# Two output buffers in place of four behind the last product of a fused attention and feed-forward kernel

### Which function is being tuned?

```python
scores = scale * np.matmul(q, k.transpose(0, 1, 3, 2))
kth = np.partition(scores, -top_k, axis=-1)[..., -top_k:-top_k + 1]
scores = np.where(scores >= kth, scores, -1000000000.0)
scores = scores - np.max(scores, axis=-1, keepdims=True)
attn = np.exp(scores)
attn = attn / (np.sum(attn, axis=-1, keepdims=True) + 1e-09)
x = np.matmul(attn, v)                    # then (2304 tokens, 512)
h = x @ w_in                              # 512 -> 2048
x = (h * (1.0 / (1.0 + np.exp(-1.702 * h)))) @ w_out
a, b = x @ w1, x @ w2                     # 512 -> 1024
y = (a * b @ w3) @ w_out2                 # 1024 -> 1024 -> 512
```

### What does the change do?

The buffer y_out has two blocks in place of four. Block i goes to place i % 2, and the semaphores of the stores are two in place of four: each counts the stores of one place, two in a chunk. The copy of block 0 or 1 waits for all stores of its place of the chunks before, the copy of block 2 or 3 for the store of block 0 or 1 of its own chunk as well. Nothing is put in the space that is left.

```diff
-    ysb = sb("y_out", [P, KD, CHUNK], FP32, at=pinned["piece"] + 2 * WBLK * CHUNK * 2)
-    assert pinned["y_out"] + KD * CHUNK * 4 <= pinned["identity"]
+    ysb = sb("y_out", [P, 2, CHUNK], FP32, at=pinned["piece"] + 2 * WBLK * CHUNK * 2)
+    assert pinned["y_out"] + 2 * CHUNK * 4 <= pinned["identity"]
...
-    y_copied, y_stored = sem("y_copied"), [sem(f"y_stored{i}") for i in range(KD)]
+    y_copied, y_stored = sem("y_copied"), [sem("y_stored0"), sem("y_stored1")]
...
-                sp.dma_start(out_d[u.i * P:(u.i + 1) * P, bass.ds(u.c.count(CHUNK), CHUNK)], ysb[:, u.i, :]
-                             ).then_inc(y_stored[u.i], 16)
+                sp.dma_start(out_d[u.i * P:(u.i + 1) * P, bass.ds(u.c.count(CHUNK), CHUNK)], ysb[:, u.i % 2, :]
+                             ).then_inc(y_stored[u.i % 2], 16)
...
             for stored in y_stored:
-                sp.wait_ge(stored, 16 * NCHUNK)
+                sp.wait_ge(stored, 16 * NCHUNK * KD // 2)
...
-                    wait(act, y_stored[u.i], u.c.count(16))
+                    wait(act, y_stored[u.i % 2], u.c.count(16 * KD // 2, 16 * (u.i // 2)))
                     par = u.c.off % 2
-                    act.activation(ysb[:, u.i, :], src, ACT.Copy, scale=y_scale[:, par:par + 1]
+                    act.activation(ysb[:, u.i % 2, :], src, ACT.Copy, scale=y_scale[:, par:par + 1]
                                    ).then_inc(y_copied, 1)
```

### Where does the old version spend its time?

One profiled execution on the slowest core, in us unless ns is written; L12 is line 12 of the kernel. 1 busy time (PEld: TensorE's weight loads), 2 busy tenths in 40 slices (PEclk: granted clock), 3 DMA queues, 4 the chain that ended last, 5 costly groups with the idle time before them and its releaser, 6 DMA issues.

```text
span 1141.6 us, 27527 instructions
## 1 busy us (share of the span) xinstructions
PE 1055.8 (92%) x9452; PEld 754.8 (66%) x9452; DVE 876.7 (77%) x1970; ACT 686.1 (60%) x1346; POOL 566.9 (50%) x806
## 2 busy tenths in 40 slices
PE   2499888687999999999999989999999999999989
PEld 0244456465567777777777767777777777887767
DVE  5999999887798789877998699878987898422010
ACT  2358788877875567645765576647765686434112
POOL 1334678776675446543755356534753475413101
PEclk9999999787899999999999999999999999999999
DMA  9953532574454051424042232603140304032144
GB/s 295 381 210 111 166 115 69 133 209 162 150 151 115 2 144 42 136 70 116 23 113 59 73 88 78 157 21 118 41 131 1 96 19 121 12 96 93 56 141 141
DMA packets 63471, 127.14 MB, mean 111 GB/s; under 512 B 5728, under 2 KB 22624, under 8 KB 61536
## 3 DMA queue, kind: packets, MB, share of 16 engines
q1 hardware_dynamic: 63328, 125.33, 37.0%
HBM read 112.20 MB, written 13.11 MB: 110 GB/s over the span
## 4 chain that ended last, share of the span: by engine, by line
PE 69%; DVE 11%; issue 7%; POOL 6%; ACT 3%; DMA 2%; SPq 1%; DVEq 0%; POOLq 0%; ACTq 0%
PE ff_ps L702 50%; PE x_T_ps L661 7%; PE probs_T_ps L630 6%; PE scores_ps L616 5%; DVE peaks L1026 2%; DMA v_three_quarters<-v_rows_in 2%; POOL scores L1191 1%; DVE search L992 1%; POOL g_low L1227 1%; PE ff_ps L694 1%; DVE top L975 1%; DVE top L983 1%; POOL scores L1216 1%; DVE search L986 1%; DVE search L980 1%
## 5 line engine op out<-in xcount | busy, mean ns | idle before, releaser
L1191 POOL TENSOR_TENSOR scores<-scores,penalty 128x576 f32<-128x576 f32 x144 | 203.2, 1411 | 139.3 <-ACT penalty L801 134.3
L702 PE MATMUL ff_ps<-x_high,w_ring 128*128 128x288 f16 x1024 | 196.3, 288 | 3.8 <-DVE x_low L1124 3.8
L801 ACT ACTIVATE penalty<-scores,edges 128x576 f32<-128x576 f32 x144 | 110.8, 769 | 80.1 <-POOL edges L1199 79.7
L702 PE MATMUL ff_ps<-x_T_high,w_in_high 128*128 128x288 f16 x512 | 149.5, 292 | 6.7 <-DVE gate L1010 6.6
L630 PE MATMUL probs_T_ps<-identity,scores 128*128 128x128 f32 x720 | 113.3, 291 | 42.4 <-POOL scores L1216 39.7
L702 PE MATMUL ff_ps<-x_T_low,w_in_high 128*128 128x288 f16 x512 | 148.9, 291 | 0.0
L702 PE MATMUL ff_ps<-x_T_high,w_in_low 128*128 128x288 f16 x512 | 148.7, 290 | 0.0
L702 PE MATMUL ff_ps<-x_low,w_ring 128*128 128x288 f16 x512 | 147.2, 288 | 0.0
L702 PE MATMUL ff_ps<-g_high,w_out_high 128*128 128x288 f16 x512 | 147.0, 287 | 0.0
L702 PE MATMUL ff_ps<-g_low,w_out_high 128*128 128x288 f16 x512 | 146.6, 286 | 0.0
L702 PE MATMUL ff_ps<-g_high,w_out_low 128*128 128x288 f16 x512 | 146.6, 286 | 0.0
(11 more groups left out here) (90 smaller groups left out, 2184.5 us busy)
## 6 DMA issues: line engine op xcount, KB each, us to landing
w_ring<-second_weights SPq DMA_DIRECT2D x192, 256.0 KB, 2.7
queries<-q_T SPq DMA_DIRECT2D x32, 288.0 KB, 4.5
keys<-k_T SPq DMA_DIRECT2D x16, 576.0 KB, 8.5
second_weights<-piece_split SPq DMA_DIRECT2D x24, 256.0 KB, 4.4
out<-y_out SPq DMA_DIRECT2D x32, 144.0 KB, 2.8
v_rows<-v_rows_in SPq DMA_DIRECT2D x8, 512.0 KB, 4.2
w_T<-w_T_in SPq DMA_DIRECT2D x1, 4096.0 KB, 39.5
whole_weight<-w_in SPq DMA_DIRECT2D x2, 2048.0 KB, 16.5
```

Of the source, the lines that this page charges most:

```text
L702: last = nc.tensor.matmul(out, stationary[i], moving[j], start=first and n == 0, stop=last_one and n == 2)
L801: act.activation(pen[:, :], sc[:, t.ring(RING), :], ACT.Relu, bias=thr[:, r:r + 1], scale=-PENALTY).then_inc(pen_done, 1)
L1191: pool.tensor_tensor(row, row, pen[:, :], ALU.subtract).then_inc(masked_done, 1)
```

### What were the times without the change?

| | |
|---|---|
| median of 3 runs | 1145.47 us (1143.4 to 1145.49) |
| the profiled execution | 1143.4 us, span 1141.6 us |
| busy share of the span | TensorE 92%, VectorE 77%, ScalarE 60%, GpSimd 50% |
| chain that ended last, by engine | TensorE 69%, VectorE 11%, issue 7%, GpSimd 6%, ScalarE 3% |
| VectorE busy from 550 to 557 us | 7.00 us |
| ScalarE busy from 550 to 557 us | 5.28 us |
| copies to y_out | 32, 0.501 us each, first at 404.1 us, last at 1138.8 us |

### What was expected?

TensorE was taken to lead most of the chain (69% of the span), which passes through ScalarE's x_T_high and VectorE at chunk boundaries. Six boundaries (22.8 us) plus chunk 6 (about 3 us): 1145.5 + 25.8 = 1171.3 us, range 1159 to 1187 us.

### Did it help?

New time over old: 1.0173, so slower.

| | before | after |
|---|---|---|
| median | 1144.58 us (4 runs) | 1166.03 us (4 runs) |
| span of the profiled execution | 1141.6 us | 1160.8 us |
| mean granted TensorE clock | 0.973 | 0.975 |
| busy TensorE / VectorE / ScalarE | 92% / 77% / 60% | 91% / 75% / 59% |
| ScalarE idle before copies to y_out, released by a store | none | 48.5 us in 8 waits |

The changed kernel is slower by a ratio of 1.0173 (95% interval 1.0156 to 1.019). That ratio goes by all 37 executions of the changed kernel, whose median is 1164.46 us, 19.9 us above the kernel before; the four of the table alone give 21.5 us. The busy times hardly moved; idle time was added. This is the same chunk boundary as in the earlier trace rows, in the timeline of the kernel after (start us, us, what, idle before and its releaser). Block 0 was copied at 525.22 us there and at 525.03 us before, so the two can be read side by side.

The account below looks back on a forecast made before the run.

Parts of the forecast that it names:

- the copy of block 2 would be about 6.4 us late: At the chunk boundary, ScalarE's copy waits for block 0's store: start at 537.0 us in place of 530.58 us, 6.4 us late.
- the median landing of all stores, 2.8 us: Block 0's store at the boundary: issued at 534.18 us, it lands 2.8 us later, so block 2's copy starts at 537.0 us.
- x_T_high would be 4.0 us late and VectorE with it, at a cost of 3.8 us: Behind the late copy in ScalarE's order, x_T_high starts near 538.8 us, not 534.82 us; 3.8 us counted per attention boundary.
- nothing of what VectorE lost could be made up: After the boundary VectorE is busy for 7.00 of 7.00 us from 550, so it cannot make up its loss.
- six such boundaries: Six chunks have attention beside their boundary; each loses 3.8 us, 22.8 us in all.
- chunk 6, whose wait holds x_high, would lose about 3 us: Chunk 6's y blocks stand just before x_high at 1098.85 us on the chain; the wait holds it by about 3 us.
- chunk 7, the last, would lose nothing: In the tail, no weight loads precede the stores and block 3's copy comes 2.9 us after block 2's: no loss.
- The rival, that banks, score rows and penalties would take up the stall: Buffers between engines absorb the stall, TensorE never starves, time stays at 1146 us; chance of within 0.2%: 0.06.

### Why was the prediction right, and where its terms were off?

The main cause of the measured outcome: with two buffers the copy of output block 2 waits for the store of block 0, and that store is issued only after weight loads that wait for the end of block 3's matmuls. With that wait alone put into the four-buffer kernel it took 1164.03 us against 1141.59 us; with two buffers and the stores issued ahead of the loads it took 1141.96 us. Behind the blocked copy, in ScalarE's order, stands x_T_high, which VectorE needs for its next search.

**That the copy of block 2 would be about 6.4 us late: right.** At the five boundaries with attention it was 6.5, 7.3, 5.9, 6.5 and 6.1 us late, 6.5 us on average. The store was issued where it had been. The forecast took the median landing of all stores, 2.8 us; the stores of block 0 at these five took 3.1, 3.7, 2.4, 2.9 and 2.6 us in the changed kernel, 2.9 us on average. At chunk 1 (525 us) the store took 3.7 us, and the copy was 7.3 us late (12.89 us after block 0's copy, 5.55 us before). The median of the changed kernel, 2.0 us, would have misled: it mixes in the stores of blocks 2 and 3, which go out one by one behind the delayed copies and took 1.7 us in most cases. A wait for a store is to be priced by the stores that are waited for. The Trainium skill, "DMA: Bandwidth & Descriptors", section "Anatomy of one DMA — SWDGE (gpsimd) path", fits one DMA as a fixed 2.0 us, most of it the confirmation of the write, and the bytes over 436 GB/s. For the 144 KB of a store that is an estimate of 2.3 us; the stores of this trace, which SyncE issues, took 1.7 to 3.7 us, and the seven of block 0 that a copy waited for 2.4 to 3.7 us.

**That x_T_high would be 4.0 us late and VectorE with it, at a cost of 3.8 us: right in mechanism, the cost too high.** Over the five boundaries with attention x_peak was 3.75 us late on average, and the period grew by 2.89 us. The step that failed was that nothing of what VectorE lost could be made up, as it was busy throughout from 550 to 557 us: at three of the boundaries 0.5 us of the lateness was gone by the next period, and 1.05 us at the first. At chunk 1 x_T_low was 4.54 us late at the boundary (10 us after block 0's copy), 4.07 us late 15 us further on, and 4.0 us late from then to the end of the period, so the slack lay ahead of the busy stretch that had been looked at. At chunk 2 the difference was 1.7 us, and that VectorE did not make up: before the change TensorE ran at half its clock for 3.3 us of this period, and after the change it did not (last section). Without chunk 2 the periods grew by 3.26 us on average, for 3.9 us late. With two buffers and ScalarE's copies moved behind x_T_high, x_peak was on time and 3.9 us of the 14.5 us were left. With three buffers the penalty, ScalarE's operation ahead of x_T_high, was on time and x_peak 2.53 us late, and 8.4 us were left. So the path goes through x_T_high and VectorE.

**That there are six such boundaries: wrong, there are five.** That the sixth cost about what was forecast is luck. At chunk 5 (1010 us) the last attention tile is nearly done and no search is left for VectorE: its x_peak came on time, 3.39 us after block 0's copy before and after. The cost there was 4.43 us in place of 3.8 us, by another way: TensorE waited for the PSUM bank of block 2. The timeline of the kernel after:

```profile
1030.63 0.89 ACT L853 ACTIVATE y_out<-ff_ps,y_scale 128x288 f32<-128x288 f32 x2 [7.60 <-DMA out<-y_out]
1031.19 0.30 PE L702 MATMUL ff_ps<-x_T_high,w_in_high 128*128 128x288 f16 x1 [2.59 <-ACT y_out L853]
```

2.6 us of the 4.4 us are this wait; the other 1.8 us are told in the last section.

**That chunk 6, whose wait holds x_high, would lose about 3 us: right.** The first matmul of chunk 7's a block began 13.05 us after block 0's copy in place of 9.85 us, 3.2 us later, as ScalarE's x_high stood behind the two blocked copies. The period grew by 2.8 us; the 0.4 us between came back by the clock (last section).

**That chunk 7, the last, would lose nothing: right.** From its block 0's copy to the end of the span took 8.6 us before and after; no load stands ahead of its stores.

The terms forecast 25.8 us. The periods of the profiled executions grew by 14.5 + 4.4 + 2.8 = 21.7 us; the medians of four differ by 21.5 us, and the median of all 37 executions of the changed kernel lies 19.9 us above. The sum was 4 to 6 us too high, almost all of it at the five boundaries, where 3.8 us each had been counted (19 us) and 14.5 us were measured. The rival, that banks, score rows and penalties would take up the stall, holds for the penalty, as far as the runs show: 6.5 us late on average with two buffers and on time with three, it left no mark on the periods, which in both kernels grew by 0.9 us less than x_peak was late. It does not hold for x_T_high, which had no buffer between it and VectorE's next search.

### What carries over to other kernels?

Before a buffer is made scarcer, find out when its release is issued, not only how long it takes: here the landing of a store (3.0 us on average) was harmless, and the loads ahead of it in SyncE's program, tied to matmuls of a later block, made the loss. The wait of a copy is priced by what stands behind it in the same engine's order: the same wait cost 14.5 us at five boundaries ahead of x_T_high and 3.9 us behind it. Moving the stores ahead of the loads makes two buffers as good as four (ratio 1.0003, 0.9988 to 1.0018).

### What did the runs show of the hardware?

After the 2.6 us wait at chunk 5 TensorE came back at full pace and fell to half shortly afterwards. Stretches of the kernel after, TensorE alone: us, busy, instructions, granted clock, DMA share, GB/s.

```profile
1027.00:1029.00 2.00, 1.60 (x14) 1.00 0.67 163
1029.00:1031.00 2.00, 0.00 (x0) 1.00 0.61 216
1031.00:1033.00 2.00, 1.81 (x11) 0.71 0.42 148
1033.00:1035.00 2.00, 2.00 (x10) 0.50 0.00 0
1035.00:1037.00 2.00, 2.00 (x17) 0.94 0.00 0
```

The granted clock is 1.00 (2.4 GHz) over the pause, and 0.50 (1.2 GHz) in the stretch from 1033 us, when the matmuls already follow one another again. In the timeline they start at 1031.19 us, 0.12 us apart; from 1031.8 to 1035.1 us they are 0.24 us apart. On the chain the 24 matmuls behind the pause took 4.78 us; at 0.124 us each, as before it, they take 3.0 us. That is the other 1.8 us of chunk 5: a wait of 2.6 us cost 4.4 us. With three buffers TensorE waited 0.98 us there, the granted clock stayed at 1.00 over the stretch from 1007 to 1040 us, and the period grew by 1.15 us. The Trainium skill, "TensorE: Matmul & The Clock Gate", section "Part 1: The HAM clock gate", says that a clock gate halves TensorE's clock after idleness and opens it by activity; the trace agrees on the two levels, and shows that the half-speed stretch can fall on the work behind the pause.

The clock also explains chunk 6: its period grew by 2.82 us with two buffers and by 3.80 us with three, though the first matmul of a was 3.2 us late with two and 2.8 us with three. Here TensorE pauses in every kernel, 3.79 us before the change, 6.98 us with two buffers and 6.56 us with three. By the spacing of the matmuls, those behind the pause ran at half pace for 3.4 us before, for 2.6 us with two buffers (to 1123.9 us, of matmuls that start at 1121.31 us) and for 5.4 us with three (granted clock 0.50 in all of 1111 to 1117 us). Half of each is lost, so two buffers got 0.4 us back and three lost 1.0 us more: 3.2 - 0.4 and 2.8 + 1.0 us are the two figures. With two buffers the clock had fallen at about 1117.2 us, 4.1 us before the work resumed, and with three at about 1110.2 us, 1.3 us before it, so with two more of the slow stretch passed in the pause.

And it explains chunk 2. TensorE pauses there in every kernel, for 2.42 us before the change and 2.50 us after it. Before the change the clock fell when work had resumed, after it the clock did not fall. Stretches of the kernel before, then of the kernel after, TensorE alone:

```profile
684.00:686.00 2.00, 1.23 (x13) 1.00 0.06 16
686.00:688.00 2.00, 2.00 (x12) 0.51 0.01 4
688.00:690.00 2.00, 2.00 (x12) 0.64 0.00 0
...
691.00:693.00 2.00, 1.30 (x13) 1.00 0.06 16
693.00:695.00 2.00, 2.00 (x20) 1.00 0.01 4
695.00:697.00 2.00, 2.00 (x19) 1.00 0.00 0
```

The matmuls from 686.1 to 689.4 us are 0.24 us apart, the same ones after the change 0.12 us: 1.6 us come back. That is nearly all of the difference between x_peak, 3.14 us late there, and the period, 1.42 us longer. With three buffers the granted clock stays at 1.00 there as well. With the copies later the stretch at half clock is longer, 684.0 to 690.4 us, and x_T_low goes from 0.45 us late ahead of it to 1.81 us late behind it.

Why the clock falls during one pause, behind another, and not at all around a third of nearly the same length was not tried. A time between two kernels can hold a microsecond or two of this kind, which neither the waits nor the busy times tell.
